# Start addresses of the float32r tensors in a fused attention and two-MLP kernel

**Profile.** The page is one execution under the profiler, slowest core; times in us unless marked ns, Lnnn a source line. Parts: engine busy times, 40 slices in busy tenths (PEclk is TensorE's granted clock), DMA queues, the critical chain, the costliest instruction groups (busy, mean ns, idle before and its releaser), DMA issues. The chain is left out here.

```text
span 1870.6 us, 21403 instructions
## 1 busy us (share of the span) xinstructions
PE 1842.2 (98%) x8514; PEld 1495.7 (80%) x8514; DVE 561.5 (30%) x806; ACT 508.7 (27%) x874; POOL 568.0 (30%) x445
## 2 busy tenths in 40 slices
PE   7988999999999999999999999999999999999999
PEld 5777788888888888888888788888888888888887
DVE  5886551414142323324141212121212121212111
ACT  4554421212121222222223332222223222222222
POOL 1243533232313232322234542232322222222221
PEclk9998999999999999999999999999999999999999
DMA  8873310100101010101012211010101010101000
GB/s 272 300 264 117 103 57 1 35 10 0 45 0 45 0 45 0 45 0 45 0 67 69 94 42 45 1 45 0 45 0 45 0 45 0 45 0 45 0 23 23
DMA packets 51042, 94.31 MB, mean 50 GB/s; under 512 B 6978, under 2 KB 6978, under 8 KB 51010
## 3 DMA queue, kind: packets, MB, share of 16 engines
q1 hardware_dynamic: 51008, 93.86, 15.1%
q10 hardware_dynamic: 2, 0.00, 0.0%
HBM read 65.54 MB, written 28.31 MB: 50 GB/s over the span
## 5 line engine op out<-in xcount | busy, mean ns | idle before, releaser
L194 PE MATMUL up_ps<-x_part,W_late 128*128 128x512 f32 x2592 | 628.6, 396 | 1.0 <-DVE tmp_a L116 1.0
L194 PEld LDWEIGHTS up_ps<-x_part,W_late 128*128 128x128 f32 x2592 | 487.0, 188 | 117.7 <-DVE tmp_a L116 1.5
L1102 POOL TENSOR_TENSOR h_part<-hid,h_part 128x512 fp32r<-128x512 f32 x144 | 189.8, 1318 | 548.1 <-ACT h_part L1127 548.1
L871 POOL TENSOR_TENSOR h_part<-hid,h_part 128x512 fp32r<-128x512 f32 x108 | 146.6, 1357 | 563.5 <-ACT h_part L910 563.5
L988 PE MATMUL down_ps<-h_part,W_rest 128*128 128x512 f32 x1296 | 311.0, 391 | 0.4 <-POOL W_rest L876 0.4
L194 PE MATMUL up_ps<-x_part,W_ready 128*128 128x512 f32 x1296 | 303.3, 392 | 4.6 <-DVE x_part L161 3.4
L194 PEld LDWEIGHTS up_ps<-x_part,W_ready 128*128 128x128 f32 x1296 | 244.1, 189 | 57.7 <-issue 5.6
L988 PEld LDWEIGHTS down_ps<-h_part,W_rest 128*128 128x128 f32 x1296 | 243.3, 188 | 54.5 <-POOL W_rest L876 0.8
L1155 DVE TENSOR_TENSOR hid<-hid,up_ps 128x512 f32<-128x512 f32 x144 | 99.1, 688 | 623.2 <-ACT hid L1120 623.2
L947 DVE TENSOR_TENSOR hid<-hid,up_ps 128x512 f32<-128x512 f32 x108 | 74.3, 688 | 538.2 <-ACT hid L901 538.2
L1187 PE MATMUL down_ps<-W_late,h_part 128*128 128x512 f32 x864 | 209.1, 391 | 0.0
(11 more groups left out here) (107 smaller groups left out, 1120.0 us busy)
## 6 DMA issues: line engine op xcount, KB each, us to landing
k_sb<-kT SPq DMA_DIRECT2D x16, 576.0 KB, 4.8
q_sb<-qT SPq DMA_DIRECT2D x8, 1152.0 KB, 5.9
xT<-result SPq DMA_DIRECT2D x8, 1152.0 KB
x_raw<-xT SPq DMA_DIRECT2D x9, 1024.0 KB, 6.7
yT<-result SPq DMA_DIRECT2D x9, 1024.0 KB
x_raw<-yT SPq DMA_DIRECT2D x9, 1024.0 KB, 7.0
v_sb<-v SPq DMA_DIRECT2D x8, 1024.0 KB, 7.5
out<-result SPq DMA_DIRECT2D x8, 1024.0 KB
```

The source lines that it names most:

```text
L194: last = nc.tensor.matmul(bank, W.tile(u, w, k), mlp_in.part[:, x, k, :], start=(k == 0 and j == 0), stop=(k == mlp_in.K - 1 and j == len( ...
L871: nc.gpsimd.tensor_tensor(h_part[:, f % R, 1, :], hid[:, f % R, :], h_part[:, f % R, 0, :].bitcast(F32), ALU.subtract).then_inc(h_lo, 1)
L1102: nc.gpsimd.tensor_tensor(h_part[:, f % R, 1, :], hid[:, f % R, :], h_part[:, f % R, 0, :].bitcast(F32), ALU.subtract).then_inc(h_lo, 1)
```

**Timings so far.**

| | us |
|---|---|
| median of 3 runs | 1868.82 |
| lowest, highest | 1868.15, 1873.16 |
| span of the profiled execution | 1870.6 |
| TensorE matmul busy | 1842.2 (98%) |
| TensorE weight load busy | 1495.7 (80%) |
| VectorE, ScalarE, GpSimd busy | 561.5, 508.7, 568.0 |

**Computes.**

```
# attention: batch 8, 8 heads, seq 576, head_dim 64, 32 packed queries
p_packed = sm_attn(p, k, v)                  # softmax attention
out      = sm_attn(q, p_packed, p_packed)
# x: 4608 tokens x 512
xn = x / sqrt(mean(x * x) + 1e-6) * rms_g
g  = xn @ w_gate                             # 512 x 1536
x  = (g * sigmoid(g) * (xn @ w_val)) @ w_out # w_out 1536 x 512
h  = x @ w_in                                # 512 x 2048
y  = (h * sigmoid(1.702 * h)) @ w_out2       # 2048 x 512
```

**Change tried.** Every float32r tensor is allocated at a multiple of 128 bytes; the others stay at multiples of 32. x_part, h_part and h2_part are allocated with four more elements, and used from the fifth on, so that they start 16 bytes behind a multiple of 128. Shapes, instructions and their order are the same.

```diff
+LINE = 128
+SHIFT = 4
...
         def sb(name, shape, dt=F32):
-            return ctx.enter_context(nc.sbuf_tensor(name, shape, dt))
+            return ctx.enter_context(nc.sbuf_tensor(name, shape, dt, align_bytes=LINE if dt == F32R else 32))
...
-        self.part = sb("x_part", [P, 2, K, T], F32R)
+        self.part = sb("x_part", [P, SHIFT + 2 * K * T], F32R)[:, SHIFT:].rearrange("p (j k t) -> p j k t", j=2, k=K)
...
-    h_part = sb("h_part", [P, R, 2, T], F32R)
+    h_part = sb("h_part", [P, SHIFT + R * 2 * T], F32R)[:, SHIFT:].rearrange("p (r j t) -> p r j t", r=R, j=2)
...
-    h_part = sb("h2_part", [P, R, 2, T], F32R)
+    h_part = sb("h2_part", [P, SHIFT + R * 2 * T], F32R)[:, SHIFT:].rearrange("p (r j t) -> p r j t", r=R, j=2)
...
-        W_ready = whole.enter_context(nc.sbuf_tensor("W_ready", [P, READY, 2 * BANK], F32R))
+        W_ready = whole.enter_context(nc.sbuf_tensor("W_ready", [P, READY, 2 * BANK], F32R, align_bytes=LINE))
...
-        W_late = whole.enter_context(nc.sbuf_tensor("W_late", [P, NU - READY, 2 * BANK], F32R))
+        W_late = whole.enter_context(nc.sbuf_tensor("W_late", [P, NU - READY, 2 * BANK], F32R, align_bytes=LINE))
...
-        W_rest = whole.enter_context(nc.sbuf_tensor("W_rest", [P, REST, 2 * BANK], F32R))
+        W_rest = whole.enter_context(nc.sbuf_tensor("W_rest", [P, REST, 2 * BANK], F32R, align_bytes=LINE))
```

**Effect.** The kernel now needs 0.7% more time.

| | before | changed |
|---|---|---|
| median, us | 1869.53 (4 runs) | 1882.05 (4 runs, 1881.39 to 1884.98) |
| ratio to before, 95% interval | | 1.007 [1.0057, 1.0082] |
| span of the profiled execution, us | 1870.6 | 1879.6 |
| mean granted TensorE clock | 0.995 | 0.996 |

The account below looks back on a forecast made before the run. TensorE was taken to bound the kernel by its matmul pace; gains of 32.6 and 5.4 us less a loss of 6.3 us summed to 31.7 us, so 1837 us, range 1798 to 1885.

Parts of the forecast that it names:

- What bounds the kernel: Both MLP stages: TensorE busy 100.00 and 99.93 of 100 us, other engines under a third, so slower writes are hidden.
- The layout modulo 128: Before the change: W_ready and x_part start at 0 of 128 bytes, W_late, W_rest and both h_part at 32.
- the upward products from the later weight tensors, W_late and W_rest: Both MLPs: stationary weights move from 32 to 0, gaining 1728 x 10.6 + 1296 x 11 ns, 32.6 us.
- A shift of the moving one costs nothing that shows: All large matmuls: the moving operand's start is free; a stationary operand at 32 costs 10 to 12 ns a matmul.
- the prediction's alternative of 1805 us: If shifting the moving operand is itself a gain, as 234 against 228 ns may mean, the end is near 1805 us.
- The downward products of the gated MLP: Gated stage: 1296 matmuls gain 4 ns each, 5.4 us, with stationary weights at 0.
- The loss of the downward products of the sigmoid MLP: Sigmoid stage: h_part is stationary and starts at 16, so 1296 matmuls lose 5 ns each, 6.3 us.
- The fast pace: Pairs with both starts at 0: 224 and 221 ns after taking off overlap; 223 ns taken for a stationary operand at 0.
- The rival named for slower: Both operands need the same residue and every differing pair runs at 234 ns: 1898 us; slower had chance 0.26.
- The reading that was preferred to it: The stationary operand's residue sets the pace: 223 ns at 0, 234 at 16; the moving operand's shift costs nothing.

**Why the prediction was wrong.**

The forecast was 1837 us, faster by 31.7 us; the kernel took 1882.05 us against 1869.53, slower by 0.7% (ratio 1.007 [1.0057, 1.0082]). The range of 1798 to 1885 us held the time, the direction was missed.

**The main cause of the outcome** is the 16-byte start of the activations (x_part and h_part). It makes the pace, the mean distance from the start of one matmul to the start of the next, 231 to 233 ns in the groups that had run at 227.6 to 228.5. The same alignment without the 16 bytes took 1865.25 us, ratio to before 0.997 [0.996, 0.998], so the 16 bytes cost 16.8 us, and the alignment to 128 bytes by itself gave back only 0.3%. Part of that cost is the start at 16 as such: with weights and activations alike 16 bytes behind a multiple of 128, the time was 1880.84 us, and the pairs with equal residues modulo 256 ran at 231.0 ns, not at 227 to 228.

**What bounds the kernel** was right: TensorE, by its pace alone. In both MLPs it was busy over 99.9 of 100 us before and after, with an unchanged granted clock of 1.00, and the loss is in its pace: 432 matmuls in 100 us for 435. The other engines stayed hidden, and GpSimd's writes into the shifted tensor took 1312 ns after 1318.

**The layout modulo 128** was right (before the change x_part and W_ready at 0, the later tensors at 32), **but 128 is the wrong modulus**, and this step failed first. The prediction credited 32.6 us to the upward products from the later weight tensors, W_late and W_rest, because these would come to a multiple of 128. Their pace went from 233.5 to 232.9 ns, worth 1.8 us. These weights and W_ready had come to multiples of 128 that differ by 128, and x_part lies with W_ready: with alignment alone, x_part and the later weights both at multiples of 128 but 128 apart, the pairs ran at 232.8 ns. With 128 bytes of padding ahead of the later weights besides, they ran at 226.7 to 226.8 ns and the kernel took 1842.8 us. With the 16-byte gain tensor padded and put ahead of all others, no shift, and so all large operands at multiples of 256, it took 1841.22 us, ratio 0.9839 [0.9823, 0.9856]: 28.4 us faster than before. So a gain of nearly the forecast size was to be had, with another modulus and without the 16 bytes.

**"A shift of the moving one costs nothing that shows"** failed too, and it is the step behind the sign. It was read from pairs in which both operands lay at 32 of 128 and ran at about 228 ns. Those pairs were fast because the two were equal, not because the moving one is free to shift: with the activations shifted by 32 bytes against aligned weights no group was below 233 ns and the kernel took 1887.58 us. That a shift of the moving operand might even be a gain, the prediction's alternative of 1805 us, fell with it. The downward products of the gated MLP, credited with 5.4 us (1296 x 4 ns is 5.2), lost 3.6 us in the changed kernel (228.5 to 231.3 ns), and the upward ones from W_ready, credited with no change, lost 5.1 us.

**The loss of the downward products of the sigmoid MLP** (h_part stationary, W_late and W_rest moving) went the way forecast and nearly by the size: 6.5 us for 6.3 (228.4 to 233.4 ns). The reason given, the stationary start at 16 alone, does not carry it: the products from W_ready on the same h_part ran at 231.6 ns, after 233.1.

**The fast pace was mis-sized.** 221 to 224 ns for pairs with both starts at 0 of 128 was worked out by taking an overlap of 156 ns off the busy time of a group at the end of each run of 24 or 12 matmuls. In the loops the first three f (steps over the hidden dimension) have no downward products between them, so their upward products are one run, and there are half as many ends. With an overlap of 162 ns (390 less 228), the 66.4 us that 288 upward matmuls from W_ready were busy in the gated MLP give (66.4 us - 6 x 0.162) / 288, 227.2 ns; the 22.5 us of 96 in the sigmoid MLP give (22.5 us - 4 x 0.162) / 96, 227.6 ns; the distances of the starts give 227.6. A gain from 234 ns was thus 7 ns a matmul at the most, not 11. The 228.5 ns of the other fast pairs was no lower limit either: their runs began slow behind a slow run (229 to 233 ns for the first five of 12 downward products in the gated MLP) and went on at 226.4 to 227.8; with all large operands at multiples of 256 all twelve took 226.6 to 226.8.

**The rival named for slower**, that pairs of different residue run at 234 ns, was nearly right: with the 16 bytes all pairs differ, and none ran below 231 ns. It gave 1898 us instead of 1882. By an estimate from the paces, 6 us of the difference come from 223 ns taken as the fast pace that is lost instead of 227.6 (1296 x 4.6 ns), and 7 us from the pairs 16 bytes apart, which ran at 231.3 to 231.5 ns and not at 234 (2592 x 2.6 ns). It lacked that equal residues are not enough, as both at 16 ran at 231.0. It had a chance of 0.26 although the rows spoke for it: equal at 0 was fast, equal at 32 was fast, unequal was slow. The reading that was preferred to it, that only the stationary operand's residue costs, needed the pairs with both at 32 to be slow, and they were not.

The Trainium skill says in "TensorE: Matmul & The Clock Gate", in the section "Step-by-step: what each phase is for", that TensorE has two SBUF read ports and that loading the next tile's weights does not steal read bandwidth from the running matmul. Here, with the same instructions in the same order, the pace varied from 226.7 to 233.9 ns with nothing but the start addresses of the two operands, and it was their distance that counted (both at 0 or both at 128 fast, one at each slow). So in this kernel the two reads are not free of one another; the measurement decides. In "SBUF — State Buffer", section "Operand start alignment", it says that an operand must start at a multiple of its element size. A start at 16 bytes is one for these 4-byte elements, and the kernels with it run; its price in time is 231.0 ns a matmul against 227 to 228.

What inside the chip makes the period of 256 bytes was not tried and stays open, as does what 16 bytes would cost on top of the layout with all at multiples of 256.

**What to carry to other kernels.**

Where TensorE is saturated by matmuls of 512 columns with a weight load behind each, look at the start addresses of the moving and of the stationary tensor in the compiled program, modulo 256 bytes: equal at 0 or 128 ran at 227 to 228 ns here, equal at 160 at 228.5, equal at 16 or 144 at 231, and unequal at 229 to 234. A run of a fast pair behind one of a slow pair was slow for up to five matmuls, so the last few ns come only when all pairs are equal. A 16-byte tensor in the middle of an allocation order stood for 1.6% of the whole here (ratio 0.9839 with it padded and put first), for some 100 bytes of a partition. Before a pace is read off a group's busy time, count from the loop how many unbroken runs of matmuls it has, or compare the mean duration of one matmul (389, 391, 396 ns) between groups instead.

**What the runs showed of the hardware.**

- Pace of float32r matmuls, 128x128 stationary by 512 columns, by how many bytes the moving start lies above the stationary one, modulo 256: 0 at multiples of 128: 226.7 to 228.0 ns; 0 with both at 160: 228.3 to 228.5; 0 with both at 16 or 144: 231.0; 16: 231.3 to 231.5; 32: 233.2 to 233.5; 64: 229.2 to 229.7; 96: 233.6; 112: 231.6; 128: 232.7 to 232.8 (233.3 to 233.6 with starts at 16 and 144); 144: 232.9; 160: 233.9; 192: 233.0 to 233.3; 224: 233.1 to 233.5; 240: 233.4.
- The distance is not symmetric: moving 64 above stationary 229 to 230 ns, moving 64 below it 233.
- Behind a run with unequal starts, the first matmuls of a run with equal starts are slow (before: five at 229 to 233 ns, then 226.4 to 227.8; alignment alone: three at 230 to 232 ns, then 226.3 to 227.1); with all pairs equal and at multiples of 256, none (226.6 to 226.8).
- The mean duration of a matmul in the trace follows the pace (389 ns at 227, 396 ns at 234), and the granted clock is 1.00 in the stretches of both MLPs in every run.
- A start at 16 bytes did not slow GpSimd's writes (1312 and 1355 ns, before 1318 and 1357).
